# A fused attention and MLP kernel: the addition of x moved from TensorE to VectorE, and a new order of the next batch's k, q and kv work

### What does this kernel compute?

```python
q_s = softmax(q, axis=head_dim);  k_s = softmax(k, axis=seq)      # attention without a score matrix
x = q_s @ (k_s^T @ v)                                             # per head, 64x64 products kv
h = gelu(x @ w_in); u, v = halves(h)                              # first MLP
v_s = w_sg @ layernorm(v) + b_sg
x = x + (u * v_s) @ w_out                                         # <- "x +" is what the change moves
u = x + V^T U^T mixing over the tokens (rank 32)
out = u + relu(u @ w_ch1) @ w_ch2                                 # second MLP, D -> 2048 -> D
```

### What does the change do?

- TensorE: the four matmuls by the identity at the head of each `y_t` are gone. The `identr` tile is gone too.
- GpSimd: `x_sum` adds the high and low part of x into the place of the low part (`xT_sum`), after the u half has read them.
- VectorE: `y_t_out` moves from ScalarE to VectorE and adds `xT_sum` as it writes `us`.
- TensorE's order: `kv(n, 1)` goes behind `gating(b, 3)`; the transposes `kmax_T(n, 1)` go into `y_t(b, 1)`, ahead of its last quarter; `x(n, 0)` goes ahead of the last two `y`.
- The steps of the next batch around w_out are reordered on the other engines to suit, as the diff shows.

```diff
+        xT_sum, _ = place("xT_sum", [P, KT, SXD], F32, o)      # same place as xT_lo
...
-            def y_t(b, m):
+            def y_t(b, m, inner=None):
...
                 slot = YT_SLOT[m]
-                for part in (xT_hi, xT_lo):
-                    for h in range(2):
-                        mm(feat_bank(slot, h)[:, 0:HALF], identr[:, :], part[:, m, h * HALF:(h + 1) * HALF],
-                           start=(part is xT_hi), stop=False)
                 for kk in range(KT):
+                    if kk == 3 and inner is not None:
+                        inner()
...
-                                 False, kk == KT - 1)
+                                 kk == 0, kk == KT - 1)
@@ TensorE, batch
                 gating(b, 2)
+                gating(b, 3)
                 if not last:
                     kv(n, 1)
-                gating(b, 3)
...
                 y_t(b, 0)
-                if not last:
-                    kmax_T(n, 1)
-                y_t(b, 1)
+                y_t(b, 1, None if last else lambda: kmax_T(n, 1))
...
                     qT(n, 3, (yl_ready.sem, yl_ready.done(b, 1)))
+                    x(n, 0)
                 for i in range(3, TT):
                     y(b, i)
                 if not last:
-                    for m in range(KT):
+                    for m in range(1, KT):
                         x(n, m, (yl_ready.sem, yl_ready.done(b, 2)) if m == 2 else None)
@@ ScalarE, batch
-                    kv_h(n, 1)
                     v_hi_(n, 2)
...
                 g_h(b, 3)
                 if not last:
+                    kv_h(n, 1)
                     qT_h(n, 0)
                     v_hi_(n, 3)
...
-                y_t_out(b, 0, first)           # all four y_t_out leave this queue
...
                     qT_h(n, 1)
+                    q_exp(n, 2)
                     k_exp(n, 2)
                     k_exp(n, 3)
...
                     v_4(n, 3)
-                    q_exp(n, 2)
                     q_exp(n, 3)
-                y_t_out(b, 3, first)
+                if not last:
+                    kv_h(n, 2)
                 y_h(b, 0)
-                if not last:
-                    kv_h(n, 2)
                 y_h(b, 1)
...
                 y_h(b, 2)
                 if not last:
+                    kv_h(n, 3)
                     qT_h(n, 3)
-                    kv_h(n, 3)
+                    x_h(n, 0)
@@ GpSimd
+            def x_sum(b, m):
+                pool.wait_ge(u_done.sem, u_done.done(b, 3))
+                nc.gpsimd.tensor_tensor(xT_sum[:, m, 0:S], xT_hi[:, m, 0:S].bitcast(F32), xT_lo[:, m, 0:S].bitcast(F32),
+                                        ALU.add).then_inc(xs_ready.sem, 1)
...
-                for m in range(3):
-                    g_l(b, m)
+                g_l(b, 0)
+                g_l(b, 1)
+                x_sum(b, 0)
+                g_l(b, 2)
+                for m in range(1, KT):
+                    x_sum(b, m)
...
                     v_lo_(n, 2)
+                    q_sub(n, 2)
                     v_lo_(n, 3)
-                    q_sub(n, 2)
+                    k_lo_(n, 2)
+                    q_mul(n, 2)
                     q_sub(n, 3)
-                    k_lo_(n, 2)
                     k_lo_(n, 3)
-                    q_mul(n, 2)
                     q_mul(n, 3)
@@ VectorE
+            def y_t_out(b, m, first):
+                dve.wait_ge(yt_done.sem, yt_done.done(b, m))
+                dve.wait_ge(xs_ready.sem, xs_ready.done(b, m))
...
+                ve.tensor_tensor(halves(us[:, m]), feat(YT_SLOT[m]), halves(xT_sum[:, m, 0:S]), ALU.add
+                                 ).then_inc(yt_ready.sem, 1)
@@ VectorE, batch
                     kv_inv(n, 0)
+                    k_max(n, 2)
+                gate(b, 2)
+                if not last:
                     kv_l(n, 0)
-                gate(b, 2)
-                if not last:
-                    kv_inv(n, 1)
-                    kv_l(n, 1)
-                    k_max(n, 2)
...
                 gate(b, 3)
                 if not last:
-                    k_max(n, 3)
+                    kv_inv(n, 1)
                 g_l3(b)
...
                 if not last:
+                    kv_l(n, 1)
+                    k_max(n, 3)
+                y_t_out(b, 0, first)
+                if not last:
                     qT_l(n, 0)
                     k_colmax(n, 1)
-                    qT_l(n, 1)
...
+                y_t_out(b, 1, first)
+                if not last:
+                    q_max(n, 2)
                     k_sub(n, 2)
                     k_sub(n, 3)
-                    q_max(n, 2)
...
+                y_t_out(b, 2, first)
+                if not last:
+                    qT_l(n, 1)
+                    q_sum(n, 2)
+                y_t_out(b, 3, first)
+                if not last:
                     q_max(n, 3)
-                    q_sum(n, 2)
                     q_sum(n, 3)
                     kv_inv(n, 2)
+                    kv_l(n, 2)
...
                 y_l(b, 0)
-                if not last:
-                    kv_l(n, 2)
                 y_l(b, 1)
```

More of the change, by code:

```diff
@@ L178, in fused_block @@
         ident, _ = place("ident", [P, P])
-        identr, _ = place("identr", [P, P], F32R)
         minus_half, _ = place("minus_half", [P, 1])
@@ L226, in fused_block @@
         xT_hi, _ = place("xT_hi", [P, KT, SXD], F32R)
-        xT_lo, _ = place("xT_lo", [P, KT, SXD], F32R)
+        xT_lo, o = place("xT_lo", [P, KT, SXD], F32R)
+        xT_sum, _ = place("xT_sum", [P, KT, SXD], F32, o)
         g_hi, g_at = place("g_hi", [P, KT, S], F32R)
@@ L347, in fused_block @@
         s_const = sem("s_const")
-        s_identr = sem("s_identr")
         s_zero = sem("s_zero")
@@ L387, in fused_block @@
         xl_ready = event("xl_ready", 4)
+        xs_ready = event("xs_ready", 4)
         v_done = event("v_done", 5)
@@ L1021, in batch @@
                 gating(b, 2)
+                gating(b, 3)
                 if not last:
                     kv(n, 1)
-                gating(b, 3)
                 if first:
-                    pe.wait_ge(s_identr, 1)
                     pe.wait_ge(s_lo["wout"], KT)
@@ L1235, in t1_h @@
                 copy(t1s[:, :], psum[:, T1_BANK, :]).then_inc(t1h_ready.sem, 1)
[L1237 to L1241, removed]
             def mix_c(b, m):
@@ L1253, in _ @@
             act.wait_ge(s_const, 4)
-            copy(identr[:, :], ident[:, :]).then_inc(s_identr, 1)
             def wsg_f(js):
@@ L1455, in batch @@
                     small_weights()
-                y_t_out(b, 0, first)
                 if last:
                     ub0_h()
-                if first:
-                    act.wait_ge(s_lo["u"], 1)
-                y_t_out(b, 1, first)
                 if not last:
                     qT_h(n, 1)
+                    q_exp(n, 2)
                     k_exp(n, 2)
                     k_exp(n, 3)
-                if first:
-                    act.wait_ge(s_lo["v"], 1)
-                y_t_out(b, 2, first)
                 if not last:
@@ L1471, in batch @@
                     v_4(n, 3)
-                    q_exp(n, 2)
                     q_exp(n, 3)
-                y_t_out(b, 3, first)
-                y_h(b, 0)
                 if not last:
                     kv_h(n, 2)
+                y_h(b, 0)
                 y_h(b, 1)
@@ L1944, in gate @@
                 ve.tensor_tensor(g_full[:, m], g_full[:, m], tmp_u[:, m % 2], ALU.mult).then_inc(gf_ready.sem, 1)
+            def y_t_out(b, m, first):
+                dve.wait_ge(yt_done.sem, yt_done.done(b, m))
+                dve.wait_ge(xs_ready.sem, xs_ready.done(b, m))
+                if not first:
+                    dve.wait_ge(st_u[m], b * 32)
+                elif m == 1:
+                    dve.wait_ge(s_lo["u"], 1)
+                    dve.wait_ge(s_lo["v"], 1)
+                ve.tensor_tensor(halves(us[:, m]), feat(YT_SLOT[m]), halves(xT_sum[:, m, 0:S]), ALU.add
+                                 ).then_inc(yt_ready.sem, 1)
             def g_l3(b):
@@ L2114, in batch @@
                     kv_inv(n, 0)
-                    kv_l(n, 0)
+                    k_max(n, 2)
                 gate(b, 2)
                 if not last:
-                    kv_inv(n, 1)
-                    kv_l(n, 1)
-                    k_max(n, 2)
+                    kv_l(n, 0)
                 else:
@@ L2129, in batch @@
                 if not last:
+                    kv_l(n, 1)
+                    k_max(n, 3)
+                y_t_out(b, 0, first)
+                if not last:
                     qT_l(n, 0)
                     k_colmax(n, 1)
-                    qT_l(n, 1)
                     if first:
                         v4_l()
+                y_t_out(b, 1, first)
+                if not last:
+                    q_max(n, 2)
                     k_sub(n, 2)
                     k_sub(n, 3)
-                    q_max(n, 2)
+                else:
+                    ub0_l()
```

(13 more changed lines are left out.)

### What did one profiled run look like?

The page is one execution under the profiler, slowest core; times in us unless marked ns, Lnnn a source line. Parts: engine busy times, 40 slices in busy tenths (PEclk is TensorE's granted clock), DMA queues, the critical chain, the costliest instruction groups (busy, mean ns, idle before and its releaser), DMA issues.

```text
span 1435.9 us, 20744 instructions
## 1 busy us (share of the span) xinstructions
PE 1389.5 (97%) x7673; PEld 1216.5 (85%) x7673; DVE 929.4 (65%) x1463; ACT 676.7 (47%) x1124; POOL 698.7 (49%) x504
## 2 busy tenths in 40 slices
PE   5999999999999999998999999999999999999997
PEld 4898989899898989897888888888888888888886
DVE  6776868686877769573345555845666555755554
ACT  5755555565555555543344333543354333543332
POOL 6674736364463647342374445633555345634320
PEclk9999999999999999999999999999999999999999
DMA  8323131313223231031431322142111411112111
GB/s 218 95 56 89 47 90 35 79 37 80 62 55 88 54 89 46 29 102 48 156 107 44 134 60 59 45 145 75 55 34 59 176 35 53 60 45 102 60 44 59
DMA packets 177470, 107.87 MB, mean 75 GB/s; under 512 B 105280, under 2 KB 154560, under 8 KB 176384
## 3 DMA queue, kind: packets, MB, share of 16 engines
q1 hardware_dynamic: 173376, 106.05, 25.5%
q10 hardware_dynamic: 4032, 0.98, 0.3%
HBM read 88.12 MB, written 18.87 MB: 75 GB/s over the span
## 4 chain that ended last, share of the span: by engine, by line
PE 67%; DVE 17%; POOL 7%; ACT 4%; issue 3%; ACTq 1%; DMA 0%; DVEq 0%; SPq 0%; POOLq 0%
PE psum L980 9%; PE psum L982 9%; PE psum L981 9%; PE psum L914 7%; PE psum L917 7%; PE psum L916 7%; PE psum L738 5%; POOL us L1644 2%; DVE g_full L1944 2%; DVE kmx L1821 2%; POOL q_full L1617 1%; DVE tmp_u L1940 1%; DVE tmp_u L1928 1%; DVE vn_full L1921 1%; PE psum L726 1%
## 5 line engine op out<-in xcount | busy, mean ns | idle before, releaser
L1602 POOL TENSOR_TENSOR w_lo<-w_full,w_hi 128x768 fp32r<-128x768 f32 (+1 forms) x72 | 177.5, 2468 | 159.9 <-ACT w_hi L1163 159.1
L2081 DVE TENSOR_TENSOR r_buf<-psum,r_buf 128x512 f32<-128x512 f32 x260 | 178.8, 689 | 79.8 <-PE psum L982 72.8
L980 PE MATMUL psum<-hid_hi,w_hi 128*128 128x512 f32 x576 | 225.4, 391 | 0.2 <-DVE hid_lo L2053 0.2
L982 PE MATMUL psum<-hid_hi,w_lo 128*128 128x512 f32 x576 | 224.3, 389 | 0.0
L981 PE MATMUL psum<-hid_lo,w_hi 128*128 128x512 f32 x576 | 224.1, 389 | 0.0
L1163 ACT ACTIVATE hid_full<-psum 128x512 f32<-128x512 f32 x128 | 76.6, 598 | 232.2 <-PE psum L917 232.2
L914 PE MATMUL psum<-ub_hi,w_hi 128*128 128x512 f32 x448 | 176.2, 393 | 0.0
L917 PE MATMUL psum<-ub_hi,w_lo 128*128 128x512 f32 x448 | 174.5, 390 | 0.0
L916 PE MATMUL psum<-ub_lo,w_hi 128*128 128x512 f32 x448 | 174.4, 389 | 0.0
L1390 ACT ACTIVATE hid_hi<-hid_full 128x512 fp32r<-128x512 f32 x128 | 79.5, 630 | 145.4 <-DVE hid_full L2071 118.3
L2053 DVE SCALAR_TENSOR_TENSOR hid_lo<-hid_full,hid_hi 128x512 fp32r<-128x512 f32 x128 | 92.0, 720 | 58.2 <-ACT hid_hi L1390 58.1
(11 more groups left out here) (172 smaller groups left out, 3389.6 us busy)
## 6 DMA issues: line engine op xcount, KB each, us to landing
w_full<-in_moe_w_ch SPq DMA_DIRECT2D x40, 512.0 KB, 3.7
w_full<-in_moe_w_ch SPq DMA_DIRECT2D x40, 256.0 KB, 2.7
v_full<-in_v SPq DMA_DIRECT2D x32, 256.0 KB, 2.8
u_scratch<-us SPq DMA_DIRECT2D x32, 256.0 KB, 2.1
r_buf<-u_scratch SPq DMA_DIRECT2D x16, 512.0 KB, 8.6
out_dram<-obuf SPq DMA_DIRECT2D x8, 1024.0 KB, 6.6
k_full<-in_k SPq DMA_DIRECT2D x62, 128.0 KB, 2.7
q_full<-in_q SPq DMA_DIRECT2D x60, 128.0 KB, 2.7
```

The source lines that it names most:

```text
L980: mm(o, w2_hi[:, s, r, wc], hid_hi[:, s, r, ch], start=(fresh and r == 0), stop=False)
L982: last = mm(o, w2_lo[:, s, r, wc], hid_hi[:, s, r, ch], start=False, stop=(full and r == 1))
L1602: return nc.gpsimd.tensor_tensor(o, a, hi.bitcast(F32), ALU.subtract)
L2081: ve.tensor_tensor(r[:, n, ch, :], psum[:, n, :], r[:, n, ch, :], ALU.add).then_inc(e_ready.sem, 1)
```

### What were the times without the change?

| | |
|---|---|
| time, median of 3 runs (lowest to highest) | 1439.6 us (1439.22 to 1439.81) |
| profiled execution: its own time, its span | 1437.76 us, 1435.9 us |
| TensorE (PE) busy | 1389.5 us (97%) |
| VectorE (DVE) busy | 929.4 us (65%) |
| ScalarE (ACT) busy | 676.7 us (47%) |
| GpSimd (POOL) busy | 698.7 us (49%) |
| granted TensorE clock, mean | 0.997 |
| second half (second MLP) | from about 680 us to the end |

### What happened to the run time?

Run time went up by 0.68%.

| | before | changed |
|---|---|---|
| time, median | 1439.4 us (1437.7 to 1439.8) | 1448.9 us (1446.3 to 1451.5) |
| ratio to before, 95% interval | 1 | 1.0068 (1.0048 to 1.0088) |
| span of the profiled execution | 1435.9 us | 1448.7 us |
| TensorE busy, x instructions | 1389.5 us, x7673 | 1388.0 us, x7545 |
| VectorE / ScalarE / GpSimd busy | 929.4 / 676.7 / 698.7 us | 959.3 / 660.1 / 750.6 us |

What follows compares the result with a forecast made beforehand. TensorE was taken to bound the kernel where the change acts: 1439.6 - 25 (17 for identity matmuls, 8.5 for gated-tile waits) + 9 for new waits is about 1423 us. Forecast 1422 us, range 1411 to 1432.

Steps and rivals of the forecast that it cites:

- +8 to +12 us: Ahead of the fourth kv product: nearly 2 us new waiting in each of seven batches, a little given back.
- What leaves TensorE's queue leaves the time: On TensorE, working 69.05 of 71 us: taking out the identity matmuls, 32 groups of 0.53 us, gives 17 us.
- The waits for the last gated tile vanish, 8.5 us: At w_out: second kv product put ahead removes waits of 5.2 and 3.3 us over seven batches, 8.5 us.
- VectorE has room, and GpSimd sits idle while its sums run: VectorE has room for four additions, about 0.8 us each; GpSimd is idle while its four sums run.
- The strongest way to the other side: Longer chain also delays x products and transposes' results, 4 us in each of seven batches: 28 us, 1443 us; slower 0.03.

### Why was the prediction wrong?

**The main cause.** The change is 9.5 us slower because its new queue order makes TensorE wait 2.9 us in each of seven batches ahead of the fourth kv product, and because TensorE's clock is granted at half behind each of these waits. The third kv's scaling and remainder stand on VectorE and ScalarE behind the fourth q pair's sum and exponential, and these stand behind the last of the four additions that were moved to VectorE. With the third kv's two steps put ahead of the fourth q pair's two, and nothing else changed, the kernel took 1431.7 us instead of 1448.9. With the whole chain ordered as it is needed it took 1419.6 us.

**The step that failed: "+8 to +12 us" for the new waits.** The prediction named the chain link by link, gave it 6.0 us from the end of w_out, set 4.15 us of TensorE work against it, and took the rest, nearly 2 us in each of seven batches, at its length. The mechanism was right and its price was not. The wait was 2.9 us: the chain took 6.55 us, and TensorE had only 3.6 us of work in that time. The waits for kv remainders grew by 19.1 us over seven batches (1.5 to 20.6), and behind them came the low clock, which the prediction put at nothing. In the two profiles everything but the matmuls and the gated tile's waits comes to 18.8 us of idle time and 16.3 us of low clock, 35 us where the sum had 9. The length alone would have stayed inside the stated range (seven times 0.9 us is 6 us above the forecast of 1422); with the clock it did not.

**"What leaves TensorE's queue leaves the time": not on the ground that was given.** It was read from a busy share (69.05 of 71 us). The size of the work was right: 17.0 us of matmuls, and in the 1419.6 us version TensorE's busy time falls by 17.2. But the matmuls alone taken out of the old kernel gave 2.4 us. Its waits for GpSimd's k remainder rose from 1.2 to 10.0 us and those for the gated tile's high part from 5.2 to 8.9 us. A TensorE that is 97% busy can have other engines right behind it, and then the share does not tell how much there is to win.

**"The waits for the last gated tile vanish, 8.5 us": right in direction, 5.3 us in size.** 5.2 and 3.3 us became 1.5 and 1.7, and a wait for GpSimd's remainder of a gated tile grew by 2.2.

**What was left out: the clock.** The price of a wait was taken to be its length. In the changed kernel's profile the granted clock was 0.50 for 3.4 or 6.8 us behind every one of the 2.9 to 3.1 us waits, and TensorE's busy time was 16.3 us above what its matmuls take at full clock. -17.0 us of matmuls, +13.5 us of idle time and +16.3 us of low clock give +12.8 us, which is what the two profiled spans differ by. How much of that is the clock's own price was measured by filling the wait with repeated transposes: the clock stayed at 1.00 and the kernel took 1443.0 us instead of 1448.9, with 2.6 us of added work in the last batch, so 8.5 us; the rest turned into a wait of the x product, 1.2 us in each batch, that had been hidden. The Trainium skill, "TensorE: Matmul & The Clock Gate", section "HAM oscillation — how this bites in real kernels", describes waits between bursts of matmuls that set the clock back again and again. By that, the trace agrees: seven waits, seven falls. The waits of its example are for DMA and 3 to 5 us long; here waits of 2.9 us for VectorE were enough.

**"VectorE has room, and GpSimd sits idle while its sums run": wrong in the old order, right in the new.** With the addition moved and the old order kept the kernel took 1450.2 us, and 1437.5 us with GpSimd's sums left out. With the sums left out of the changed kernel it still took 1448.9 us. The sums hurt where they run beside the multiplication that leads to w_out (1.36 us in the mean instead of 1.14). That the new order gives that stretch slack, by putting the second kv product there, is the likely reason why they cost nothing in it; no run tests it.

**The strongest way to the other side** was a longer chain that also delays the x products, 4 us in each batch, 1443 us. The place was right and the length was not (2.9 us); the missing part was the clock. It had 3 in 100, far too little for a chain that had been seen in the listing and was priced from durations alone. The measured 1448.9 us lies beyond even this.

What stays open: why a fall lasts 3.4 us at one wait and 6.8 us at the next, with waits of 2.9 and 3.1 us. No run was made for it.

### What carries over to other kernels?

When work is taken from the busiest engine, find out how far behind the next ones stand before the gain is counted; a kernel with just that work taken out says it in one run. When a step is moved to another engine's queue, follow what now stands behind it, and put every step in the order in which its reader needs it: here the third kv's copy and remainder, put ahead of the fourth q pair's exponential and sum, were worth 17.2 us, and the full order 29.3 us (1448.9 to 1419.6). A wait of some 3 us on TensorE cost more than its length here, by about 8 us over seven of them, so a long wait has to be priced with the clock behind it.

### What did the hardware show?

- The granted clock went to 0.50 behind every wait of 2.9 to 3.1 us that came out of a stretch of dense matmuls, while two waits of 1.0 to 1.3 us in each batch (with the new order and the addition taken back, 1438.0 us) left it at 1.00 but for 3.4 us near the end of the first half. Shorter waits are not always harmless, though. With the addition moved and the old order kept (1450.2 us) it fell behind five of six waits of 2.1 to 2.3 us, and with the fourth q pair pulled forward (1437.3 us) it fell in four of seven batches behind a wait of 1.2 us ahead of the third kv product. No run here shows what decides it. At 0.50 a 128x128 by 128x130 product of kv went from 0.11 us to 0.21 us each. One of those four batches, the wait and then two stretches:

```profile
429.38 0.33 PE L677 MATMUL psum<-v_hi,k_hi 128*128 128x130 f32 x1 [1.20 <-POOL k_lo L1584]
```

```profile
429.00:430.00 1.00, 0.62 (x6) 1.00 0.00 0
431.00:432.00 1.00, 1.00 (x6) 0.50 0.00 0
```

- A VectorE step on ten columns waited for GpSimd. In the changed kernel the same small step took 1.01 us beside a running k remainder of GpSimd (435.31 to 436.88 us), where it ended with it, and 0.17 us where GpSimd stood still:

```profile
435.05 0.81 DVE L1856 TENSOR_REDUCE qsum<-q_full 128x10 f32<-128x640 f32 x1
435.90 1.01 DVE L1858 TENSOR_SCALAR qsume<-qsum 128x10 f32<-128x10 f32 x1
...
440.68 0.82 DVE L1856 TENSOR_REDUCE qsum<-q_full 128x10 f32<-128x640 f32 x1 [2.15 <-ACT q_full L1186]
441.54 0.17 DVE L1858 TENSOR_SCALAR qsume<-qsum 128x10 f32<-128x10 f32 x1
```

  The reduction ahead of it takes 0.81 and 0.82 us, both times beside a running k remainder. The gated multiplication with two inputs in SBUF took 1.36 us in the mean beside GpSimd's sums and 1.14 us without them (addition moved, old order). The Trainium skill, "SBUF — State Buffer", section "Who interferes with whom", says that such a step and one with two SBUF inputs can share a port pair with GpSimd and be held up for a whole instruction, and that reductions never are. By that, the trace agrees.
